# Remaining channels of the down projection as plain fp32 matmuls in 64 x 64 corners

**Profile.** How to read it: one execution, slowest core, us unless ns; L and a number is a source line. 1 busy time by engine, 2 the same in 40 slices (tenths; PEclk the granted TensorE clock), 3 DMA queues, 4 the chain that set the end, 5 groups by cost and what they waited for, 6 DMA issues and landing times.

```text
span 1120.0 us, 22859 instructions
## 1 busy us (share of the span) xinstructions
PE 1114.0 (99%) x9718; PEld 916.0 (82%) x9718; DVE 855.2 (76%) x773; ACT 692.3 (62%) x691; POOL 12.7 (1%) x29
## 2 busy tenths in 40 slices
PE   9999999999999999999999999999999999999998
PEld 6888888888888888888888888888888888888886
DVE  8999878776787778867778777787767877766665
ACT  7878755576655665566654666556655566665554
POOL 4000000000000000000000000000000000000000
PEclk9999999999999999999999999999999999999999
DMA  5022100100000000010000100001000000000000
GB/s 168 22 67 67 30 1 1 30 30 1 1 1 30 29 1 1 1 35 24 1 1 2 56 1 1 1 27 32 1 1 1 1 29 1 1 1 1 29 1 29
DMA packets 13044, 21.30 MB, mean 19 GB/s; under 512 B 1184, under 2 KB 5792, under 8 KB 12960
## 3 DMA queue, kind: packets, MB, share of 16 engines
q1 hardware_dynamic: 12880, 19.99, 6.0%
q0 software_dynamic: 64, 0.00, 0.0%
q10 hardware_dynamic: 16, 0.00, 0.0%
HBM read 13.70 MB, written 6.29 MB: 18 GB/s over the span
## 4 chain that ended last, share of the span: by engine, by line
PE 99%; DVE 1%; ACT 0%; issue 0%; ACTq 0%
PE h L911 31%; PE acc L1004 31%; PE acc_rem L1015 20%; PE h L924 15%; DVE mixed L723 0%; DVE mixed_rem L733 0%; PE acc L1033 0%; PE acc_rem L1036 0%; ACT L536 0%; PE acc L958 0%; PE acc L1094 0%; PE acc_rem L1094 0%; DVE x_lo L834 0%; PE h L1141 0%; ACTq L534 0%
## 5 line engine op out<-in xcount | busy, mean ns | idle before, releaser
L631 DVE SCALAR_TENSOR_TENSOR g<-r,scale,h 128x1024 f32<-128x1024 f32 x128 | 161.9, 1278 | 94.2 <-ACT r L414 94.1
L437 ACT ACTIVATE g_hi<-g,shift 128x1024 fp32r<-128x1024 f32 x127 | 146.6, 1154 | 114.1 <-PE acc_rem L1015 104.9
L411 ACT ACTIVATE r<-h,half 128x1024 f32<-128x1024 f32 x126 | 136.0, 1113 | 113.4 <-PE h L924 113.0
L414 ACT ACTIVATE r<-h 128x1024 f32<-128x1024 f32 x128 | 127.4, 1025 | 126.9 <-PE h L924 123.4
L911 PE MATMUL h<-x_rem,up_rem_hi 64*128 64x512 f32 x1016 | 197.8, 386 | 0.0
L1004 PE MATMUL acc<-g_lo,dn_hi 64*128 64x512 f32 x1012 | 197.0, 386 | 0.0
L1004 PE MATMUL acc<-g_hi,dn_hi 64*128 64x512 f32 x1012 | 197.0, 386 | 0.0
L1004 PE MATMUL acc<-g_hi,dn_lo 64*128 64x512 f32 x1012 | 197.0, 386 | 0.0
L1015 PE MATMUL acc_rem<-g_hi,dn_rem 64*128 64x512 f32 x1012 | 197.0, 386 | 0.0
L1015 PE MATMUL acc_rem<-g_lo,dn_rem 64*128 64x512 f32 x1012 | 197.0, 386 | 0.0
L655 DVE SCALAR_TENSOR_TENSOR g_lo<-g,shift,g_hi 128x1024 fp32r<-128x1024 f32 x127 | 162.8, 1282 | 35.0 <-ACT g_hi L437 34.9
(11 more groups left out here) (184 smaller groups left out, 1377.7 us busy)
## 6 DMA issues: line engine op xcount, KB each, us to landing
xraw<-in_x SPq DMA_DIRECT2D x7, 518.0 KB, 4.2
out<-res SPq DMA_DIRECT2D x7, 512.0 KB, 3.3
stage<-in_moe_w_out SPq DMA_DIRECT2D x6, 384.0 KB, 3.5
xraw_rem<-in_x SPq DMA_DIRECT2D x14, 129.5 KB, 4.1
out<-res_rem SPq DMA_DIRECT2D x7, 256.0 KB, 3.5
stage<-in_moe_w_in SPq DMA_DIRECT2D x6, 256.0 KB, 4.9
stage<-in_moe_w_in SPq DMA_DIRECT2D x2, 512.0 KB, 5.2
xraw<-in_x SPq DMA_DIRECT2D x2, 256.0 KB, 2.9
```

The source lines that it names most:

```text
L411: nc.scalar.activation(r[k][:], h[k][:], ACT.Relu, scale=0.5, bias=half[:, 0:1]).then_inc(r_ready if two else relu_done[k], 1)
L414: nc.scalar.activation(r[k][:], h[k][:], ACT.Relu).then_inc(r_ready, 1)
L437: nc.scalar.activation(dst[:], g[k][:], ACT.Identity, bias=shift[:, 0:1]).then_inc(hi_ready, 1)
L631: nc.vector.scalar_tensor_tensor(g[k][:], r[k][:], scale[:, 0:1], h[k][:], ALU.mult, ALU.mult).then_inc(h_used, 1)
```

**Timings so far.**

| What | Value |
|---|---|
| time, median of 3 (lowest, highest) | 1122.11 us (1122.09, 1122.7) |
| span of the profiled execution | 1120.0 us |
| TensorE busy with matmuls | 1114.0 us (99%) |
| VectorE busy | 855.2 us (76%) |
| ScalarE busy | 692.3 us (62%) |
| matmuls into acc_rem in the main loop (L1015) | 2024, 386 ns each, two at a time |
| granted TensorE clock | full over the whole span |

**Reference program.**

```python
x = einsum('hk,bskhg->bshg', softmax(weight), windows(x))    # batch 2, sequence 4096, 192 channels
h = x @ w_in                                                # layer 1, 192 -> 2048
g = where(h >= 1, h, where(h <= -1, 0, (h + 1)**2 / 4))
x = g @ w_out                                               # 2048 -> 192
h = x @ w_in2                                               # layer 2
g = s * maximum(h, 0)**2 + b
out = g @ w_out2
```

**Patch.** The remaining channels no longer use the split parts. dn_rem holds the plain fp32 weights, and each chunk's share is four fp32 matmuls of 64 rows and 64 columns that read g itself: row halves 0 and 1 go to two banks of acc_rem, batch rows 0 and 1 to its two partition halves. The eight of a pair of chunks stand together between the two sides of the main channels' matmuls of the pair. g gets four buffers instead of two. The sum at the end of a phase adds two banks of 128 partitions; in layer 2 it also adds the shift times the column sum of the weights, which g does not contain, computed once. The store of the remaining channels is split in two. In the tail, the last two chunks' shares are eight full-height products replaced by four fp32 matmuls of 128 rows.

```diff
-        dn_rem = [sb(f"dn_rem{n}", [P, CH, 2, REM], F32R) for n in (1, 2)]
+        dn_rem = [sb(f"dn_rem{n}", [P, CH, REM]) for n in (1, 2)]
 
 
...
-        g = [sb(f"g{n}", [P, B, T]) for n in range(2)]
+        g = [sb(f"g{n}", [P, B, T]) for n in range(4)]
...
-        fold = shared[0:REM]
+        fold = shared[:, 0, :]
+        res_rem = shared[:, 1, :]
...
-                sp.dma_start(out[P:D, :, bass.ds(blk * T, T)], res_rem[:]).then_inc(stored, 16)
-
-            sp.sem_inc(stored, 32)
...
-                nc.scalar.activation(fold, acc_rem[REM:P], ACT.Copy).then_inc(fold_ready, 1)
+                nc.scalar.activation(fold, acc_rem[:, 1, :], ACT.Copy).then_inc(fold_ready, 1)
...
-                    nc.vector.tensor_tensor(y_rem[0:REM], acc_rem[0:REM, 0, :], fold[:, 0, :],
-                                            ALU.add).then_inc(y_rem_ready, 1)
-                    dve.wait_ge(y_rem_ready, 2 * blk + 1)
-                    nc.vector.tensor_tensor(y_rem[REM:P], acc_rem[0:REM, 1, :], fold[:, 1, :],
-                                            ALU.add).then_inc(y_rem_ready, 1)
-                    dve.wait_ge(y_rem_ready, 2 * blk + 2)
+                    nc.vector.tensor_tensor(y_rem[:], acc_rem[:, 0, :], fold, ALU.add).then_inc(y_rem_ready, 1)
+                    dve.wait_ge(y_rem_ready, blk + 1)
                     dve.sem_inc(rem_drained, 1)
                 else:
-                    dve.wait_ge(stored, 32 * (blk + 1))
-                    nc.vector.tensor_tensor(res_rem[:], acc_rem[0:REM], fold, ALU.add).then_inc(rem_drained, 1)
+                    dve.wait_ge(stored, 48 * (blk + 1))
+                    dve.wait_ge(bias_step, 2)
+                    nc.vector.scalar_tensor_tensor(res_rem, acc_rem[:, 0, :], rem_bias[:, 0:1], fold,
+                                                   ALU.add, ALU.add).then_inc(rem_drained, 1)
+
+            def sum_rem_weights(n):
+
+                if n == 0:
+                    dve.wait_ge(w2_hi_done, parts(1, 8))
+                    nc.vector.reduce_sum(rem_sum[:, 0, :], dn_rem[1][:].rearrange("p j c -> p c j"),
+                                         AX.X).then_inc(rem_sum_step, 1)
+                else:
+                    dve.wait_ge(rem_sum_step, 1)
+                    nc.vector.tensor_copy(rem_sum[:, 1, :], rem_sum[:, 0, :]).then_inc(rem_sum_step, 1)
 
...
+            def down_rem(layer, j, S):
+
+                for t in range(B):
+                    for n, rows in enumerate(HALVES):
+                        nc.tensor.matmul(acc_rem[t * REM:(t + 1) * REM, n, :], dn_rem[layer][rows, j, :],
+                                         g[j % 4][rows, t, :], start=(j == 0),
+                                         stop=(j == CH - 1 or (n == 1 and S == 2 * NB * CH - 3)))
+
...
+            def down_main(layer, j, S, halves, opens, side):
+
+                k = j % 2
+                main = [(dn_hi[layer][:, j, :], g_hi[k]), (dn_lo[layer][:, j, :], g_hi[k]), (dn_hi[layer][:, j, :], g_lo[k])]
+                if side == 0:
+                    pe.wait_ge(hi_ready, S + 1)
+                for n, (w, v) in enumerate(main):
+                    if side == 0 and n == 2:
+                        pe.wait_ge(lo_ready, S + 1)
                     for t, rows in zip(halves, HALVES):
-                        last = nc.tensor.matmul(acc_rem[:, t, :], both[rows], hi[rows, t, :],
-                                                start=(side == 0), stop=False)
-                    if side == 0:
-                        last.then_inc(hi_rem_step, 1)
-                for side, halves in enumerate(((0, 1), (1, 0))):
-                    if side == 0:
-                        pe.wait_ge(lo_ready, 1)
-                    else:
-                        pe.wait_ge(main_step, 1)
-                    for t, rows in zip(halves, HALVES):
-                        last = nc.tensor.matmul(acc[:, t, :], dn_hi[0][rows, 0, :], lo[rows, t, :], start=False, stop=False)
-                    if side == 0:
-                        last.then_inc(main_step, 1)
-                    else:
-                        pe.wait_ge(rem_own_done, 1)
-                    for t, rows in zip(halves, HALVES):
-                        last = nc.tensor.matmul(acc_rem[:, t, :], both[rows], lo[rows, t, :], start=False, stop=False)
-                    last.then_inc(rem_own_done if side == 0 else g_used, 1)
+                        last = nc.tensor.matmul(acc[:, t, :], w[rows], v[rows, t, :],
+                                                start=(opens and j == 0 and side == 0 and n == 0),
+                                                stop=(j == CH - 1 and side == 1 and n == 2))
+                last.then_inc(g_used if side else main_step, 1)
 
             def down(layer, j, S, P0):
 
-                k = j % 2
-                both = dn_rem[layer][:, j].rearrange("p a d -> p (a d)")
-                main = [(dn_hi[layer][:, j, :], g_hi[k]), (dn_lo[layer][:, j, :], g_hi[k]), (dn_hi[layer][:, j, :], g_lo[k])]
-                opens = j == 0 and not (isinstance(P0, int) and P0 == 0)
+                opens = j == 0
                 sides = ((0, 1), (1, 0)) if j % 2 == 0 else ((1, 0), (0, 1))
                 if opens:
                     pe.wait_ge(acc_drained, P0)
-                for side, halves in enumerate(sides):
-                    if side == 0:
-                        pe.wait_ge(hi_ready, S + 1)
-                    else:
-                        pe.wait_ge(main_step, S + 1)
-                    for n, (w, v) in enumerate(main):
-                        if side == 0 and n == 2:
-                            pe.wait_ge(lo_ready, S + 1)
-                        for t, rows in zip(halves, HALVES):
-                            last = nc.tensor.matmul(acc[:, t, :], w[rows], v[rows, t, :],
-                                                    start=(j == 0 and side == 0 and n == 0),
-                                                    stop=(j == CH - 1 and side == 1 and n == 2))
-                    if side == 0:
-                        last.then_inc(main_step, 1)
-                    if side == 1:
-                        pe.wait_ge(rem_own_done, S + 1)
-                    elif opens:
-                        pe.wait_ge(rem_drained, P0)
-                    for n, v in enumerate((g_hi[k], g_lo[k])):
-                        for t, rows in zip(halves, HALVES):
-                            last = nc.tensor.matmul(acc_rem[:, t, :], both[rows], v[rows, t, :],
-                                                    start=(j == 0 and side == 0 and n == 0),
-                                                    stop=(j == CH - 1 and side == 1 and n == 1))
-                    if side == 0:
-                        last.then_inc(rem_own_done, 1)
-                    else:
-                        last.then_inc(g_used, 1)
+                down_main(layer, j, S, sides[0], opens, 0)
+                if opens:
+                    pe.wait_ge(rem_drained, P0)
+                down_rem(layer, j, S)
+                pe.wait_ge(main_step, S + 1)
+                down_main(layer, j, S, sides[1], opens, 1)
+
+            def down_pair(layer, j, S, P0):
+
+                opens = j == 0
+                sides = ((0, 1), (1, 0)) if (j // 2) % 2 == 0 else ((1, 0), (0, 1))
+                if opens:
+                    pe.wait_ge(acc_drained, P0)
+                for d in range(2):
+                    down_main(layer, j + d, S + d, sides[0], opens, 0)
+                if opens:
+                    pe.wait_ge(rem_drained, P0)
+                for d in range(2):
+                    down_rem(layer, j + d, S + d)
+                pe.wait_ge(main_step, S + 2)
+                for d in range(2):
+                    down_main(layer, j + d, S + d, sides[1], opens, 1)
 
...
-                def rem(w, v, t, stop=False):
-                    return nc.tensor.matmul(acc_rem[:, t, :], w, v[:, t, :], start=False, stop=stop)
+                def rem(j, t, stop=False):
+                    return nc.tensor.matmul(acc_rem[t * REM:(t + 1) * REM, 0, :], dn_rem[layer][:, j, :],
+                                            g[j % 4][:, t, :], start=False, stop=stop)
 
...
-                    for d in (j - LAG, j - LAG + 1):
-                        if w_dn and d in w_dn:
-                            pe.wait_ge(w1_lo_done, w_dn[d])
-                        if d == 0 and w_dn:
-                            down_first()
-                        elif d >= 0:
-                            down(layer, d, S0 + d, P0)
-                        elif before is not None:
-                            down(before, CH + d, S0 + d, P0 - 1)
+                    d = j - LAG
+                    if w_dn and d in w_dn:
+                        pe.wait_ge(w1_lo_done, w_dn[d])
+                    if d == 0 and w_dn:
+                        down_first()
+                        down(layer, 1, 1, P0)
+                    elif d >= 0:
```

(196 more changed lines are left out.)

24 lines of the change are left out of this document (8 added, 16 removed).

**Effect.** The kernel now needs 3.4% more time.

The changed kernel takes 1161.18 us (median of 4 runs, 1161.04 to 1161.33) against 1122.39 us before (median of 4 runs too): the ratio is 1.0345, with a 95% interval of 1.0333 to 1.0358. It is 38.8 us slower. The forecast time was 1160 us.

A forecast was written before the change was run, and what follows sets the result against it. TensorE was taken to bound the kernel: over 128 pairs, 49 us for shape changes less 10 us gained by the corners loses about 39 us. Likeliest 1160 us, range 1107 to 1172.

The forecast's parts named there:

- TensorE as the only bound: Whole kernel: TensorE is 99% of the chain, so the sum is its time in 128 pairs of chunks.
- The eight fp32r products of a chunk: Removed matmuls into acc_rem, four per side at 0.45 us a side: 0.90 us a chunk, 1.80 us a pair.
- the fp32 corners: Added four fp32 matmuls a chunk in 64x64 corners: if side by side, 0.86 us a chunk, 1.72 us a pair.
- the gain in the stream: Corners in place of the removed matmuls: 0.08 us less a pair, 10 us over 128 pairs.
- two changes of the array's shape a pair: Each pair of chunks: 0.19 us a change, 0.38 us a pair, 49 us in all.
- The forecast's rival that such a change is free: Change to 64x64 in each pair costs nothing; 10 us gained, 1112 us; no separate chance given.
- The worse rival: Corner blocks: second pass holds back the next corner; 3.9 us a pair, about 1380 us; chance 0.25.
- The later release of g_hi and g_lo: After each pair: buffers come free about 1.6 us later, absorbed by the following up projection, 2.72 us in its first part.
- The end: End of the kernel: claimed to stay about equal.

**Why the prediction was right.**

**What bounds the kernel.** The forecast took TensorE as the only bound and summed its time per pair of chunks. That held: TensorE has 99% of the chain before and after, and a pair went from 8.61 to 8.90 us.

**The matmuls themselves gain.** The eight fp32r products of a chunk were put at 0.90 us (1.80 us a pair), and the fp32 corners at 1.72 us a pair, if all four corners stream side by side. They do. The block of a pair, sixteen passes (two to each fp32 matmul), takes 1.88 us, and with each chunk's corners in a block of their own a block of eight takes 1.02 us, so that eight passes more cost 0.86 us, two steps of 0.43. By the period of 8.61 us the removed products were worth 1.81 us, so the gain in the stream is 0.09 us a pair, where 0.08 was forecast: 10 to 12 us over the kernel.

**The main cause: two changes of the array's shape a pair, 0.38 us together.** This is why the kernel is slower. The forecast took 0.19 us a change from the one late change in the trace before, where two matmuls took 0.66 us instead of 0.47. In the changed kernel the pair's matmuls of 64 rows and 128 columns take 6.80 us and the corners 1.72, and 0.38 us are left over: 0.16 us in and around the corner block and 0.22 us in the main matmuls behind it. So the forecast had the sum right, but not the halves: it took 0.19 us for each change, from a change to 128 rows that this kernel's loop never makes, and going in costs less than coming back. With four changes a pair instead of two, the kernel took 1209.9 us, 48.7 more, and a pair 9.29 us instead of 8.90. With the same stream time of fp32 passes in matmuls of 128 columns, and so no change of shape (batch row 1 and the true weights of the remaining channels left out), it took 1119.4 us, 41.8 less. With the corners read as bf16, one pass each, a visit still cost 0.35 us. The forecast's rival that such a change is free because both shapes split the rows alike (1112 us) falls by the same numbers. The Trainium skill, TensorEngine Tiling (Array Packing), section Key Properties, says that a change of tiling mode drains the engine. The trace agrees: at each change no weights are loaded ahead, the load starts with the first matmul of the new shape, and the step into a block takes 0.32 us instead of 0.23.

**The worse rival did not come.** It had the second pass of each fp32 matmul hold back the next corner, 3.9 us a pair and 1380 us in all, with a chance of 0.25. The corner block takes 1.88 us. (Nine steps of 0.43 us in place of 1.80 us a pair would give about 1387 us, so 1380 was a little low for that rival, and the stated range, to 1172 us, left it out.) The Trainium skill, TensorE: Matmul & The Clock Gate, section Part 3: Packing small matmuls — row/col tiling, says that matmuls start and end in strict order. An order in which a second pass keeps the next corner waiting is not what the trace shows: the timeline of the changed kernel, cut to the first 0.03 us of a corner block, already has four passes begun. In the kernel before, the two passes of one fp32 matmul on the whole array began 0.43 us apart, so these four are read as one for each corner; the records do not name the corner.

```profile
576.31 0.66 PE L969 MATMUL acc_rem<-g,dn_rem 64*64 64x512 f32 x4
```

**The later release of g_hi and g_lo.** It was forecast to be absorbed by the up projection. It was: ScalarE's idle time before g_hi rose from 114.1 to 168.6 us for layer 2, and outside the first pairs and one stretch from 134 to 161 us (told below) every pair of the changed kernel stays at 8.90 us, with no wait in it.

**What missed.** The end was forecast to stay equal, and the start and the new sum of the weights were not in the sum at all. The profiled spans, 1120.0 and 1159.6 us, divide so: 126 pairs at 0.287 us more are 36.1 us; the first pair of down projections adds 0.74; VectorE's new sum over the weights adds 0.41, once; the two bias matmuls and their wait add 0.58; the end adds 1.7. That is 39.5 of 39.6 us. The forecast had 0.30 us for 128 pairs, 38 to 39 us, so it overstated the pairs by 2 to 3 us and left out 3.4 us elsewhere. The closeness of the total to a microsecond is partly luck: these two errors cancel.

The chain of waits of the changed kernel, where the sum over the weights stands between two products g and delays the second, and with it the up projection:

```profile
130.80 1.22 DVE g L649
132.02 1.90 DVE rem_sum L687
...
134.06 1.23 DVE g L636
135.28 0.04 issue
135.33 1.65 PE h L929 x12
```

SyncE's last stores in the changed kernel (timeline: start us, us to issue):

```profile
1154.50 1.11 SPq L333 DMA_DIRECT2D out<-shared  x2
1155.65 0.59 SPq L335 DMA_DIRECT2D out<-res  x1
1156.29 0.45 SPq L337 DMA_DIRECT2D out<-res  x1
```

TensorE's last block took 5.05 us, where it took 4.79 before. Most of the rest of the end is the queue of stores: all four are issued in a row behind TensorE's last matmul, and the last one starts 1.8 us behind it (1154.49 to 1156.29). Before, it started 0.7 us behind it (1116.35 to 1117.06), since the first two had been issued from 1115.20 us on, beside TensorE's last matmuls, and only the third (1116.54) stood between.

**What to carry to other kernels.**

A change of TensorE's tile shape is paid for at every change, here 0.38 us for going to 64x64 and coming back (about 0.16 and 0.22 us), so it has to be weighed against the work inside the block: a block that streams 1.72 us and saves 0.09 us cannot pay for two changes. Here one change of shape in the trace before, in a tail that runs once and between other shapes, was enough to price it to within 0.03 us a change, once multiplied by the count in the loop. If small corners are wanted, gather many of them in one block, and expect the price by the number of blocks: two blocks of half the size a pair instead of one cost another 49 us here.

**What was not expected of the hardware.**

Most of the price of a visit to another shape is paid after it, and TensorE's list of waits has none of it. The step into the block costs 0.09 us more, but the main matmuls behind it take 1.58 us instead of 1.36, and no engine is named as a releaser: only the weight loads show idle time, put down to issue. (The ends of matmuls are modelled in the trace. By the starts alone, 0.14 us of the 0.38 lie before the second step of the block, and 0.24 us at its end and behind it.) The price hardly depends on the type: 0.38 us with two-pass fp32 matmuls, 0.35 us with bf16. Going from fp32r to fp32 in one shape cost at most 0.05 us a pair.

What follows a change looks like what follows a short wait inside one shape. In the kernel with bf16 corners, the up projection once waited for VectorE; its next matmuls have the 0.50 us of those behind a corner block, and the next step takes 0.34 us:

```profile
175.09 0.39 PE L929 MATMUL h<-x_rem,up_rem_hi 64*128 64x512 f32 x2
175.53 0.50 PE L929 MATMUL h<-x_hi,up_hi 64*128 64x512 f32 x2
175.87 0.40 PE L929 MATMUL h<-x_hi,up_lo 64*128 64x512 f32 x2
```

A change of the columns alone at 128 rows does the same: in the changed kernel's tail, 128x128 matmuls behind a block of 128x64 took 0.50 us again (at 1152.83 us), with the next step 0.34 us.
